# Delta-rule attention in chunks: the triangular inverse applied inside each scan step, to u alone

### Which function is being tuned?

```python
# q, k, v: (4, 8, 768, 48), beta: (4, 8, 768)
def _attn_ref(q, k, v, beta):
    k_n = k / (np.linalg.norm(k, axis=-1, keepdims=True) + 1e-06)
    state = np.zeros((B, H, D, D)); y = np.zeros_like(q)
    for t in range(S):
        kt, vt, bt = (k_n[:, :, t], v[:, :, t], beta[:, :, t, None])
        y[:, :, t] = np.einsum('bhd,bhde->bhe', q[:, :, t], state)
        v_old = np.einsum('bhde,bhd->bhe', state, kt)
        state = state + bt[:, :, :, None] * np.einsum('bhd,bhe->bhde', kt, vt - v_old)
    return y

def reference(...):
    x = attn_out.transpose(0, 2, 1, 3).reshape(3072, 384)
    x = (sigmoid(x @ w_gate) * (x @ w_val)) @ w_out          # 384 -> 1536 -> 384
    # second layer: tokens with x @ w_skip > 0 go to one of 8 experts (384 -> 1024 -> 384)
    # and get x + p_expert * (relu(x @ w1[e]) @ w2[e]); the others are passed on
```

### Which lines change?

The stage "wu" is gone. Each scan step now has a stage "apply" between "read" and "write": z = v - k·state, then u = inverse · z by 16 matrix products, copied to `ub` by the scalar engine, and then "write" with u. Keys and inverse are no longer multiplied ahead. The rows that hold u, scores and keys are laid out by the parity of the head (g) instead of by its half (h), so the gram is split in two sets of 64-column products, one for keys and one for scores. The keys in the old layout are loaded a second time (`kn`) for the lengths alone. In the first unit, the square root is a scalar-engine Sqrt with one Newton step on the vector engine instead of a GpSimd pow, masks are made later, score copies come after the upper-half copy, the loads are in another order, and fewer warming matmuls are in the list.

```diff
-            steps.append(("write", s, j))
+            steps += [("apply", s, j), ("write", s, j)]
...
-    order += [("from_lanes", 0, 0), ("router_copy", 0, 0), ("off", 0, 0), ("warm", 1, 4), ("off", 0, 1)]
-    order += [("pt", 0, i) for i in range(3)] + [("warm", 1, 3), ("wu", 0, 0), ("norm", 1, 0), ("warm", 1, 2), ("wu", 0, 1),
-                                                 ("warm", 1, 2)]
+    order += [("from_lanes", 0, 0), ("router_copy", 0, 0), ("off", 0, 0), ("warm", 1, 2)] + [("pt", 0, i) for i in range(3)]
+    order += [("off", 0, 1), ("norm", 1, 0), ("warm", 1, 2)]
...
             dense(1.1)
-            order.append(("wu", q, 0))
-            dense(1.0)
-            order.append(("wu", q, 1))
-            dense(1.0)
             if follows:
-                order += [("gram", q + 1, 0), ("gram", q + 1, 1), ("pt", q + 1, 0)]
+                order += [("norm", q + 1, 0), ("gram", q + 1, 0), ("gram", q + 1, 1), ("pt", q + 1, 0)]
...
+        load_kn(0)
         load_first(0)
-        load_kr(0)
         load_first(1)
         load_first(2)
...
+        sp.wait_ge(dt_ready, 1)
+        load_kn(1)
         for q in range(2, Q):
             sp.wait_ge(y_done, JS * (q - 1))
             load_kr(q)
             load_kq(q)
             load_v(q)
+            sp.wait_ge(dt_ready, q)
+            load_kn(q)
...
-                dve.wait_ge(ws_done, reads(s))
-                u = u_of(s // JS, i)
-                nc.vector.tensor_tensor(u, u, ps_a[:, 0:2, 0:W4], ALU.subtract).then_inc(u_ready, 1)
+                dve.wait_ge(ks_done, reads(s))
+                z = z_of(s // JS, i)
+                nc.vector.tensor_tensor(z, z, ps_a[:, 0:4:2, 0:W4], ALU.subtract).then_inc(z_ready, 1)
...
+                elif q == 0 and i == 0:
+                    act.wait_ge(squares_summed, 1)
+                    nc.scalar.activation(length[:], sq[:], ACT.Sqrt).then_inc(root_ready, 1)
...
+            elif stage == "apply":
+                s = q
+                act.wait_ge(u_done, s + 1)
+                nc.scalar.activation(ub[:], ps_a[:, 1:4:2, 0:W4], ACT.Copy).then_inc(u_ready, 1)
...
-                for n in range(2 * G2):
-                    j, g = 2 * i + n // G2, n % G2
-                    for h in range(HH):
-                        for c in range(CG):
-                            part = slice(GP * c, GP * c + D)
-                            last = nc.tensor.matmul(
-                                banks[rows(h), c, n * 2 * C:(n + 1) * 2 * C],
-                                kq[part, q % 2, j, g, h, 0, :],
-                                kq[part, q % 2, j, g, h, :, :].rearrange("p a t -> p (a t)"), start=True, stop=True)
+                for a in range(2):
+                    for j in range(2):
+                        for g in range(G2):
+                            for h in range(HH):
+                                n, to = ((G2 * j + g, h), (2 * G2 + HH * j + h, g))[a]
+                                for c in range(CG):
+                                    part = slice(GP * c, GP * c + D)
+                                    last = nc.tensor.matmul(
+                                        banks[rows(to), c, n * C:(n + 1) * C], kq[part, q % 2, 2 * i + j, g, h, 0, :],
+                                        kq[part, q % 2, 2 * i + j, g, h, a, :], start=True, stop=True)
...
+            elif stage == "apply":
...
+                for x in range(SEQ):
+                    for c in range(CG):
+                        for g in range(G2):
+                            n, o = CN * c + G2 * (SEQ * i + x) + g, x * W2 + c * D
+                            for h in range(HH):
+                                last = nc.tensor.matmul(
+                                    ps_a[rows(g), 2 * h + 1, o:o + D], tt[rows(h), n, :], vr[rows(h), b, n * D:(n + 1) * D],
+                                    start=(s % SB == 0 and x == 0 and c == 0), stop=True, skip_group_check=True)
+                last.then_inc(u_done, 1)
+            elif stage == "write":
+                s, b = q, q // JS % 2
+                pe.wait_ge(u_ready, s + 1)
...
                 for x in range(SEQ):
-                    for g in range(G2):
+                    for h in range(HH):
                         for c in range(CG):
-                            n, o = CN * c + G2 * (SEQ * i + x) + g, W4 + x * W2 + g * D
-                            for h in range(HH):
+                            n, o = CN * c + HH * (SEQ * i + x) + h, W4 + x * D
+                            for g in range(G2):
                                 last = nc.tensor.matmul(
-                                    ps_a[rows(h), c, o:o + D], pt[rows(h), b, n, :], vr[rows(h), b, n * D:(n + 1) * D],
-                                    start=(s % SB == 0 and x == 0 and g == 0), stop=True, skip_group_check=True)
+                                    ps_a[rows(h), CG * c + g, o:o + D], pt[rows(g), b, n, :],
+                                    ub[rows(g), h, x * W2 + c * D:x * W2 + (c + 1) * D],
+                                    start=(s % SB == 0 and x == 0 and c == 1 and g == 0), stop=True, skip_group_check=True)
```

More of the change, by code:

```diff
@@ L30 @@
 EPS_NORM = 1e-6
+ROOT_MIN = 1e-15
 EPS_SUM = 1e-9
@@ L86, in scan @@
                 steps.append(("read", s, j))
-            steps.append(("write", s, j))
+            steps += [("apply", s, j), ("write", s, j)]
         return steps
     order += [("norm", 0, 0)] + [("gram", 0, i) for i in range(3)] + [event for event, _ in prepare(0)[0:5]]
-    order += [("router", 0, 0)] + [("gram", 1, i) for i in range(3)] + [("warm", 0, 12)]
+    order += [("router", 0, 0)] + [("gram", 1, i) for i in range(3)] + [("warm", 0, 14)]
     order += [event for event, _ in prepare(0)[5:]]
-    order += [("from_lanes", 0, 0), ("router_copy", 0, 0), ("off", 0, 0), ("warm", 1, 4), ("off", 0, 1)]
-    order += [("pt", 0, i) for i in range(3)] + [("warm", 1, 3), ("wu", 0, 0), ("norm", 1, 0), ("warm", 1, 2), ("wu", 0, 1),
-                                                 ("warm", 1, 2)]
-    later = prepare(1)
+    order += [("from_lanes", 0, 0), ("router_copy", 0, 0), ("off", 0, 0), ("warm", 1, 2)] + [("pt", 0, i) for i in range(3)]
+    order += [("off", 0, 1), ("norm", 1, 0), ("warm", 1, 2)]
     for step in scan(0):
+        if step[0:2] == ("apply", 1):
+            later = prepare(1)
         order.append(step)
@@ L107, in program_order @@
         if q < Q:
+            late = len(later) > 0
             while later:
@@ L111, in program_order @@
             order.append(("from_lanes", q, 0))
-            dense(2.0)
+            dense(3.0 if late else 2.0)
             order.append(("off", q, 0))
-            if follows:
-                order.append(("norm", q + 1, 0))
             dense(1.2)
@@ L183, in phase_a @@
 def phase_a(nc, ctx, g_):
-    (kq_d, kr_d, v_d, beta_d, wg_d, wv_d, wo_d, ws_d, wgt_d, w1_d, w2_d, wo_t_d, out, x2_d, lists_d, ident, counts,
+    (kq_d, kr_d, kn_d, v_d, beta_d, wg_d, wv_d, wo_d, ws_d, wgt_d, w1_d, w2_d, wo_t_d, out, x2_d, lists_d, ident, counts,
      arena, w1, w2, w_in_e) = (
-        g_[n] for n in ("kq_d kr_d v_d beta_d wg_d wv_d wo_d ws_d wgt_d w1_d w2_d wo_t_d out x2_d lists_d ident counts "
+        g_[n] for n in ("kq_d kr_d kn_d v_d beta_d wg_d wv_d wo_d ws_d wgt_d w1_d w2_d wo_t_d out x2_d lists_d ident counts "
                         "arena w1 w2 w_in_e").split())
@@ L226, in phase_a @@
     W4 = SEQ * W2
-    st = sb("st", [P, HH, W4])
+    YW = SEQ * D
+    KU = W4 + YW
+    st = sb("st", [P, G2, W4])
+    ub = sb("ub", [P, HH, W4])
     yo = sb("yo", [P, JU, CG * W2])
     tri4 = sb("tri4", [P, HH, C])
-    tri = sb("tri", [P, G2, C])
+    tri = sb("tri", [P, C])
     tri32 = sb("tri32", [P, H2])
@@ L236, in phase_a @@
     half = sb("half", [P, 1])
+    spare = sb("spare", [P, 1])
     bt = sb("bt", [P, Q, NS])
@@ L327, in _ @@
     def _(pool):
[L328 to L332, removed]
+        nc.gpsimd.memset(half[:], 0.5).then_inc(half_ready, 1)
         nc.gpsimd.memset(ident[:], 0.0).then_inc(mask_step, 1)
         nc.gpsimd.memset(tri4[:], 1.0).then_inc(mask_step, 1)
-        nc.gpsimd.memset(half[:], 0.5).then_inc(mask_step, 1)
         nc.gpsimd.memset(own[:], 1.0).then_inc(mask_step, 1)
-        pool.wait_ge(mask_step, 4)
-        nc.gpsimd.affine_select(out=ident[:], in_=ident[:], compare_op=ALU.not_equal, fill=1.0, base=0,
-                                pattern=[[-1, P]], channel_multiplier=1).then_inc(masks, 1)
+        pool.wait_ge(mask_step, 3)
         nc.gpsimd.affine_select(out=tri4[:], in_=tri4[:], compare_op=ALU.is_ge, fill=0.0, base=-1,
@@ L348, in _ @@
                                 pattern=[[H2, 4]], channel_multiplier=-1).then_inc(masks, 1)
+        nc.gpsimd.affine_select(out=ident[:], in_=ident[:], compare_op=ALU.not_equal, fill=1.0, base=0,
+                                pattern=[[-1, P]], channel_multiplier=1).then_inc(ident_ready, 1)
+        nc.gpsimd.memset(bp[:], 0.0).then_inc(pads, 1)
```

(141 more changed lines are left out.)

62 lines of the change are left out of this document (28 added, 34 removed).

### Where does the old version spend its time?

One profiled execution on the slowest core, in us unless ns is written; L12 is line 12 of the kernel. 1 busy time (PEld: TensorE's weight loads), 2 busy tenths in 40 slices (PEclk: granted clock), 3 DMA queues, 4 the chain that ended last, 5 costly groups with the idle time before them and its releaser, 6 DMA issues. The chain is left out here.

```text
span 1035.6 us, 22935 instructions
## 1 busy us (share of the span) xinstructions
PE 979.5 (95%) x10037; PEld 661.4 (64%) x10037; DVE 449.3 (43%) x1086; ACT 167.2 (16%) x352; POOL 109.6 (11%) x137
## 2 busy tenths in 40 slices
PE   6989999999999999999999999999999359999996
PEld 5875666566566566557666665666555248788785
DVE  6866753947356835734772565211011212112121
ACT  2121121120121022012102210211110011111110
POOL 4010100011010110001011001001001112212221
PEclk9989999999999999999999999999999769999998
DMA  9502003001300310040022000001900014444400
GB/s 354 234 21 89 3 17 138 2 3 35 120 3 2 108 48 2 1 154 3 1 52 104 3 1 32 18 1 18 373 22 16 32 26 158 151 158 152 153 30 27
DMA packets 29147, 74.03 MB, mean 71 GB/s; under 512 B 3944, under 2 KB 19992, under 8 KB 28160
## 3 DMA queue, kind: packets, MB, share of 16 engines
q1 hardware_dynamic: 18960, 56.74, 15.4%
q10 hardware_dynamic: 6912, 9.55, 2.6%
q0 software_dynamic: 3184, 6.39, 2.0%
HBM read 60.62 MB, written 13.00 MB: 71 GB/s over the span
## 5 line engine op out<-in xcount | busy, mean ns | idle before, releaser
L859 PE MATMUL ps<-xT,wg 128*128 128x384 f32 x576 | 208.3, 499 | 0.7 <-ACT xT L661 0.7
L879 PE MATMUL ps<-wo,prod 128*128 128x393 f32 x576 | 203.4, 501 | 2.9 <-DVE prod L558 2.9
L868 PE MATMUL ps<-xT,wv 128*128 128x384 f32 x576 | 204.6, 491 | 0.0
L558 DVE TENSOR_TENSOR prod<-sig,ps 128x384 f32<-128x384 f32 x96 | 53.2, 554 | 250.3 <-PE ps L868 249.9
L859 PEld LDWEIGHTS ps<-xT,wg 128*128 128x128 f32 x576 | 108.2, 193 | 72.0 <-issue 4.2
L879 PEld LDWEIGHTS ps<-wo,prod 128*128 128x128 f32 x576 | 105.3, 189 | 75.2 <-DVE prod L558 5.3
L868 PEld LDWEIGHTS ps<-xT,wv 128*128 128x128 f32 x576 | 107.0, 190 | 70.8 <-issue 1.3
L1131 PEld LDWEIGHTS ps_h<-xgT,arena 128*128 128x128 f32 x816 | 96.3, 196 | 5.2 <-ACT xgT L1088 1.0
L1131 PE MATMUL ps_h<-xgT,arena 128*128 128x128 f32 x816 | 96.6, 280 | 0.6 <-ACT xgT L1088 0.6
L666 ACT ACTIVATE sig<-ps 128x384 f32<-128x384 f32 x96 | 47.1, 490 | 277.1 <-PE ps L859 277.1
L1143 PE MATMUL ps_y<-arena,hT 128*128 128x384 f32 x272 | 90.5, 486 | 0.0
(11 more groups left out here) (154 smaller groups left out, 775.7 us busy)
## 6 DMA issues: line engine op xcount, KB each, us to landing
arena<-in_moe_w SPq DMA_DIRECT2D x16, 1536.0 KB, 10.6
arena<-in_kq SPq DMA_DIRECT2D x7, 1536.0 KB, 9.8
x_scratch<-x ACTq DMA_DIRECT2D x24, 196.5 KB, 4.1
arena<-in_kr SPq DMA_DIRECT2D x8, 576.0 KB, 5.3
vr<-in_v SPq DMA_DIRECT2D x8, 576.0 KB, 10.6
out<-x ACTq DMA_DIRECT2D x24, 192.0 KB, 3.2
prod<-in_turned_moe_w_out SPq DMA_DIRECT2D x1, 2304.0 KB, 11.6
wo<-in_moe_w_out SPq DMA_DIRECT2D x1, 2304.0 KB, 24.1
```

The costliest lines, as they stand in the source:

```text
L558: nc.vector.tensor_tensor(prod[:, f, :], sig[:, f % 2, :], ps_m[3 - f % 2][:, 0:CT], ALU.mult)\
L859: last = nc.tensor.matmul(ps_m[f % 2][:, 0:CT], wg[:, a, f * P:(f + 1) * P], xT[:, a, :], start=(a == 0), stop=(a == KT - 1))
L868: last = nc.tensor.matmul(ps_m[3 - f % 2][:, 0:CT], wv[:, a, f * P:(f + 1) * P], xT[:, a, :], start=(a == 0), stop=(a == KT - 1))
L879: last = nc.tensor.matmul(ps_m[t][:, 0:XW], prod[:, a, t * P:(t + 1) * P], wo[:, a, :], start=(a == 0), stop=(a == NF - 1))
```

### What were the times without the change?

| | |
|---|---|
| runs, us | 1041.93 median (1041.93, 1047.24, 1041.87) |
| profiled execution, its own time, us | 1037.31 |
| its span, us | 1035.6 |
| mean granted clock of the matrix engine | 0.974 |
| matrix engine busy, us | 979.5 (95%) |
| vector engine busy, us | 449.3 (43%) |
| scalar engine busy, us | 167.2 (16%) |
| GpSimd busy, us | 109.6 (11%) |
| both products of "wu", L760 and L763, busy us | 35.7 and 37.0 (x768 each) |
| key and score products, L717, busy us | 29.6 (x768) |
| scan: L779, L798, L809, busy us | 26.1, 15.4, 27.5 |

### What was predicted before the run?

The matrix engine was taken to bound the kernel, busy for 979.5 of 1035.6 us. From 1042 us, 15 us for seven dense units and 8 us for the earlier start were subtracted, giving 1019 us, range 1004 to 1031.

### What happened to the run time?

New time over old: 0.9614, so faster.

The changed kernel takes 1003.58 us in the median (1000.08 to 1004.82, 4 runs), the kernel before 1042.11 us in the same session. The ratio is 0.9614 with a 95% interval of 0.9574 to 0.9653, so by the medians the change is worth 38.5 us.

A forecast was written before the change was run, and what follows sets the result against it.

The forecast's parts named there:

- The dense stages of units 1 to 7: Units after the first: net 2.1 us saved per unit, over seven units 15 us.
- the start: First unit, ahead of the first dense product: the dense stage begins about 8 us earlier in all.
- The separate multiplication by the inverse: Each unit: both halves, 2.26 us for one, go; 4.5 us saved.
- The u products come back: Scan steps: 32 matmuls in each of three steps per unit, 0.50 us each time, 1.5 us lost.
- Eight instructions in one pair of quadrants run at 33 ns: Key and score products: 192 matmuls of 64 columns take 4.3 us instead of 2.95, 1.4 us lost per unit.
- the output products win only 0.5 us: Output product of each scan step, 1.07 us before: may win 0.15 us, 0.5 us per unit.
- Matrix work alone makes the dense sum: Dense stages: the matrix engine hardly waits, so matrix work per unit, times eight, makes their part of the sum.
- the square root and the score copies: First unit's chain: 4.20 us pow becomes a short square root, score copies leave; about 3 us saved.
- the stage that is gone: First unit, from the first L760 at 53.81 to the scan: 6.8 us go.
- its new product and copy: First unit's scan: each step gains a product and a copy with their waits, some 1.5 us lost.
- Pieces of 2 us between the scan steps: Between scan steps: dense pieces of about 2 us should cover the new copies.
- The feared slower ending: Scan steps: uncovered waits, 1 us in each of 24, and split products at 40 ns give 1050 us; slower 0.03.

### Why the time fell by 38.5 us, and where the prediction missed

The forecast was 1019 us with a range of 1004 to 1031; measured were 1003.6 us, just below the range. The direction and the bound were right: the matrix engine sets the time, and matrix work taken away comes back nearly in full. The saving was put 15 us too small. The dense stages of units 1 to 7 were forecast to give 15 us and gave 25.3 in the profiled pair; the start was forecast to give 8 us and gave 9.9. The other 3.6 us are the difference between this pair (34.9 us) and the medians (38.5 us), which no row assigns.

**The main cause** is less time of the matrix engine per unit. By the starts in the timelines it is 3.7 us: 4.52 us for the inverse into keys and values gone, 1.83 us for three u products back, output products 1.29 us cheaper, key and score products 0.26 us dearer. Seven dense units make 26 us of it. The trace has 25.3 us from the first dense product on, of which 1.6 us are a slower first group before, so 3.4 us per unit arrive. A part of the rest is, as an estimate, that the dense work is cut once more per unit (six instructions alone take 2.18 us, twelve together 4.17). The saving has three parts, counted here over all eight units; together they make 30 us, from which 2 us go for the dearer key and score products:

- The inverse is no longer multiplied into the keys. With these products and their copies left out (and the order of the output and u products changed, which alone moved nothing), the kernel before fell from 1042.6 to 1031.2 us: 11.4 us.
- The output products of a step need 0.61 instead of 1.04 us, because they no longer stay in the same two quadrants of the array for all 32 instructions (a product of 64 rows and 64 columns fills one of four quadrants); 24 x 0.43 = 10 us. With the changed kernel's output products put in runs of 16 in two quadrants, the group took 0.86 us on a diagonal and 0.85 us in one column half, and the kernel 1009.9 and 1007.6 us; in runs of 4 over all quadrants 0.58 us and 1002.5 us. So 0.25 of the 0.43 us are reproduced; the step from runs of 16 to 32 is read from the kernel before.
- The 96 instructions of the u products had the same handicap (two times 1.50 us per unit on one diagonal, with the key products put apart) and now visit four quadrants (three times 0.61 us): 8 x 1.17 = 9 us. This one is read from the traces; no run changed it alone.

An estimate from these groups says more: an instruction of this size takes its quadrant for about 62 ns (four quadrants at 15.6 ns each). The busiest quadrant then gives the time of a group: 16 instructions for the old output products, 1.0 us (measured 1.04); 24 for the u products put apart, 1.5 us (1.50); 36 of the 96 in half of the old stage, where key and u products alternate, 2.25 us (2.26). Two runs of 16 put only 8 in each quadrant, 0.5 us, yet took 0.86 us, as if one pair of quadrants mostly waited while the other worked; no run shows that wait itself.

**Point by point:**

- *The separate multiplication by the inverse costs 4.5 us per unit.* Right: two halves of 2.26 us, 4.52 us.
- *The u products come back at 1.5 us per unit.* They take 1.83 us. A group takes 0.61 us and not 0.50; the 0.11 us may go at the change to the large products that follow, which no run shows.
- *Eight instructions in one pair of quadrants run at 33 ns, so the key and score products, now 192 instructions of 64 columns in place of 96 of 128, lose 1.4 us per unit, and the output products win only 0.5 us.* This is the step that failed. The 33 ns were read from a group that stays in two quadrants for 32 instructions, and were applied to runs of 8. The 192 products of 64 columns take 3.21 us, 16.7 ns each with both kinds together: 0.26 us lost. The output products, also in runs of 8, win 1.29 us. Both errors together are 1.9 us per unit; less the 0.3 us by which the u products were put too low, the sum was 1.6 us per unit too small, 11 us over seven units, against the 10 us by which the dense stages missed. The working had two slips as well: 96 instructions at 16 ns and 96 at 33 make 4.7 us and not 4.3, and the old output group takes 1.04 us and not 1.07.
- *Matrix work alone makes the dense sum, with hardly a wait.* Right as a sum, though the waits moved. The kernel before waited three times in units 1 to 3, 4.1 us in all, for the solved systems ahead of the completing products; after, 0.2 us. But new waits came: 1.4 us for a copy of u, 1.2 us ahead of state reads, and 1.4 us more for the gated products of the dense layer. The idle time of the dense stages is 9.0 us before and 9.3 us after, so the waits explain nothing of the miss. With one more dense piece put ahead of the completing products in the kernel before, the waits of units 1 to 3 fell from 4.1 to 0.6 us, and its time, 1039.5 us, cannot be told from 1041.2 us.
- *The first unit ends 8 us earlier: 3 us from the square root and the score copies, the rest from the stage that is gone.* The sum was near, 9.9 us at the first dense product, partly by luck, as the first part of it did not arrive. The vector engine delivered the solved system 2.6 us earlier (at 42.98 instead of 45.60 us), but the matrix engine was still in its 28 warming instructions until 45.13, only 0.5 us earlier than before: its router product had to wait for its weights until 17.39 instead of 15.88. The gain came between 45 and 68 us, and its starts give it: 6.8 us for the stage that is gone (53.81 to 60.57), as forecast; 2.9 us, not in the sum, from the completing products to the scan, where fewer warming instructions stand, at a full clock instead of 0.89; and the scan with its new product and copy took 15.2 us instead of 14.9, where 1.5 us more were forecast. The scan before ran in part at the lower clock, so the new stage itself costs more than these 0.3 us.
- *The clock was not in the sum.* Before, the granted clock was 0.67 of full speed in 70 to 80 us and the first dense group took 3.8 us; after, it was 1.00 throughout 60 to 90 us and the group took 2.2 us. Between the two levels of 1.2 and 2.4 GHz such a difference is 1.6 us here. The three reordered kernels had the same start and showed 3.6 to 3.9 us for that group, so this part is not reliably the change's.
- *Pieces of 2 us between the scan steps cover the added copies.* Nearly right: one wait of 1.4 us for the copy of u in the whole run. The feared slower ending, an uncovered 1 us in each of 24 steps, did not come.

The Trainium skill, TensorEngine Tiling (Array Packing), section "Instruction Overhead", gives a fixed cost of about 60 cycles that makes short products cost as much as ones of 60 columns. The trace agrees as far as it goes: over four quadrants an instruction takes 15.6 ns with 48 columns (32 state products in 0.50 us), and 15.6 to 16.7 ns with 64 (48 key products in 0.75 us, 192 key and score products in 3.21 us).

What stays open: the first unit's gain was read from starts and not taken apart by a run. How long a run in two quadrants may be before it costs is bracketed only between 8 and 16 instructions, and what in the engine absorbs the short ones is not known.

### What carries over to other kernels?

Where small products fill a quarter of the array each, read the time per instruction of every group from the starts in the timeline, and order the loops so that a run of neighbours doesn't stay in two quadrants for long; changing only the order of two loops moved the changed kernel by 4.0 and 6.4 us. Before using a rate read from one group for another, check that the length of the runs is the same, not only the pattern. Before crediting a wait that is gone, add up all waits of the stretch: here others took its place. A factor that is applied to inputs ahead of a scan (here the inverse, to keys and values) may be cheaper on the result inside it, if other work lies between the steps to cover the longer chain.

### What was not expected of the hardware?

- Two row halves that write the same PSUM bank, in different partitions, ran as fast as with separate banks: 1.04 us for 32 instructions both ways, though on one diagonal, where the group is slow anyway. The completing products of the inverse, in tiles of 32 rows, have neighbours from different row tiles in one bank too and are fast: 96 instructions from 45.13 to 46.66 us, 15.9 ns each. The rule of the Trainium skill, TensorEngine Tiling (Array Packing), "Gotcha 1: PSUM Pressure", that different row tiles can't use one bank at the same time, showed no price in time here.
- 32 instructions of 48 columns took 0.58 us (output) and 0.61 us (u products) in runs of 4, 0.61 us in runs of 8, 0.86 us in runs of 16, and 1.04 us when all 32 stayed in two quadrants.
- Two 64-column products cost hardly more than one of 128: 2 x 16.7 = 33 ns against 31 ns over four quadrants.
